# Attention and expert layer: key tiles in groups of two, and the reciprocal of the denominators turned back into PSUM

## What was changed

The nine key tiles of a head are taken in groups of two: two score tiles with up to four chunk-max matmuls around them, then two PV tiles. The denominators are summed behind the PV tiles of the third group. The second transpose of the reciprocal writes into the PSUM buffer of the denominators, and the output products read it there. The query split of VectorE comes ahead of the inversion, ScalarE's rounding of queries and keys and its copy of PV take other places, and the maxima are turned so that each block of 32 queries of all five tiles lies on one partition.

```diff
-        rden = sb("rden", [P, QB, 32], fp32, attn)
-        neg_max = sb("neg_max", [P, 32], fp32r, attn)
-        max_turned = sb("max_turned", [P, 2, 32], fp32r, attn)
+        neg_max = sb("neg_max", [P, QT], fp32r, attn)
+        max_turned = sb("max_turned", [P, 2, QT * 32], fp32r, attn)
...
+        CHUNKS = [range(0, 4), range(4, 8), range(8, 12), range(12, NX), range(0)]
+        VALUES = [[(1, 6), (1, 7)], [(1, 8)], [(0, 0), (0, 1)], [(0, 2), (0, 3)], [(0, 4), (0, 5)]]
...
                 for b in range(4):
-                    sp.dma_start(row[:, :, b, :], max_turned[32 * b:32 * b + QT, n % 2, :].bitcast(fp32)
-                                 ).then_inc(row_set[n % 2], 16)
+                    sp.dma_start(row[:, :, b, :], max_turned[32 * b:32 * b + 1, n % 2, :].bitcast(fp32).rearrange(
+                        "o (j c) -> o j c", c=32)).then_inc(row_set[n % 2], 16)
...
-                    if t == 2:
+                    if t == 3:
                         copy_pv(n - 1)
-                    if t == 3:
+                    if t == 4:
                         round_w(n - FIRST_PIECE)
-                    if t == 4:
-                        round_k(n + 2, 0)
...
                     if t == 5:
-                        round_k(n + 2, 1)
-                    if t == 6:
                         round_q(n + 2)
+                    if t in (6, 7):
+                        round_k(n + 2, t - 6)
...
-                nc.vector.transpose(max_turned[:, n % 2, :].bitcast(fp32),
-                                    neg_max[:, :].bitcast(fp32)).then_inc(max_ready, 1)
+                nc.vector.transpose(max_turned[:, n % 2, :].bitcast(fp32).rearrange("p (j c) -> p j c", c=32),
+                                    neg_max[:, :].bitcast(fp32).unsqueeze(2).to_broadcast([P, QT, 32])
+                                    ).then_inc(max_ready, 1)
...
-                nc.vector.transpose(rden[:, :, :], rden_col[:, :].unsqueeze(2).to_broadcast([P, QB, 32])
+                nc.vector.transpose(den_ps[:, 0:QH].rearrange("p (b c) -> p b c", c=32), rden_col[:, :].unsqueeze(2).to_broadcast([P, QB, 32])
                                     ).then_inc(rden_ready, 1)
...
-                        rden[rows, :, :].rearrange("p b c -> p (b c)"), ALU.mult)
+                        den_ps[rows, 0:QH], ALU.mult)
...
             for n in range(-2, HEADS):
-                for j in range(QT):
-                    for c in range(CH):
-                        reduce_scores(n + 1, CH * j + c)
-                    if j < 2:
-                        split_k(n + 1, j)
+                for i, chunks in enumerate(CHUNKS):
+                    for o in chunks:
+                        reduce_scores(n + 1, o)
+                    if i < 2:
+                        split_k(n + 1, i)
                 finish_max(n + 1)
+                split_q(n + 2)
                 invert_den(n - 1)
                 store_x(n - 1)
                 if n == HEADS - 1:
                     max_of_h(0)
-                split_q(n + 2)
...
-                    pe.wait_ge(den_read, n)
+                    pe.wait_ge(x_stored, n)
...
-            VALUES = {3: (0,), 4: (1,), 5: (2, 3), 6: (4,), 7: (5,), 8: (6,)}
             for n in range(-2, HEADS):
-                for t in range(KT):
-                    score(n, t)
-                    if t < QT:
-                        score_for_max(n + 1, CH * t)
-                    if t < 2:
-                        weigh_values(n - 1, KT - 2 + t)
-                    for e in VALUES.get(t, ()):
-                        weigh_values(n, e)
-                    if t < QT:
-                        score_for_max(n + 1, CH * t + 1)
-                        score_for_max(n + 1, CH * t + 2)
-                    if t == 5:
-                        sum_p(n - 1)
-                    if n == HEADS - 1 and t >= 1:
-                        project_in(0, (t - 1) // 4, range((t - 1) % 4, (t - 1) % 4 + 1))
-            weigh_values(HEADS - 1, KT - 2)
-            weigh_values(HEADS - 1, KT - 1)
+                for i, chunks in enumerate(CHUNKS):
+                    for o in chunks[0:2]:
+                        score_for_max(n + 1, o)
+                    score(n, 2 * i)
+                    for o in chunks[2:3]:
+                        score_for_max(n + 1, o)
+                    if 2 * i + 1 < KT:
+                        score(n, 2 * i + 1)
+                    for o in chunks[3:]:
+                        score_for_max(n + 1, o)
+                    if n == HEADS - 1 and i < 4:
+                        project_in(0, i // 2, range(i % 2 * 2, i % 2 * 2 + 2))
+                    for back, t in VALUES[i]:
+                        weigh_values(n - back, t)
+                    if i == 2:
+                        sum_p(n - 1)
+            for back, t in VALUES[0] + VALUES[1]:
+                weigh_values(HEADS - back, t)
```

More of the change, by code:

```diff
@@ L328, in round_q @@
                     act.wait_ge(scored, KT * (n - 2))
-                nc.scalar.activation(q_both[:, n % 3, :], q_sum[:, n % 2, :], ACT.Copy).then_inc(q_rounded, 1)
+                nc.scalar.activation(q_both[:, n % 3, 0:SQ], q_sum[:, n % 2, :], ACT.Copy).then_inc(q_rounded, 1)
             def place_q(n):
@@ L336, in place_q @@
                     act.wait_ge(scored, KT * (n - 1))
-                nc.scalar.activation(q_row[0:D, n % 2, 0:SQ], q_both[0:D, n % 3, :].bitcast(fp32),
+                nc.scalar.activation(q_row[0:D, n % 2, 0:SQ], q_both[0:D, n % 3, 0:SQ].bitcast(fp32),
                                      ACT.Copy).then_inc(q_placed, 1)
@@ L421, in _ @@
             nc.vector.memset(k_low[D:ROW, :, :].bitcast(fp32), 1.0)
-            nc.vector.memset(chunk_max[:, :, :], 0.0)
-            nc.vector.memset(neg_max[:, :].bitcast(fp32), 0.0).then_inc(fills, 1)
+            nc.vector.memset(chunk_max[:, :, :], 0.0).then_inc(fills, 1)
             dve.wait_ge(fills, 1)
@@ L439, in finish_max @@
                 dve.wait_ge(smax_reduced, NX * (n + 1))
-                nc.vector.reduce_max(neg_max[:, 0:QT], chunk_max[:, :, :], AX.X, negate=True).then_inc(max_found, 1)
+                nc.vector.reduce_max(neg_max[:, :], chunk_max[:, :, :], AX.X, negate=True).then_inc(max_found, 1)
                 dve.wait_ge(max_found, n + 1)
@@ L460, in split_q @@
                 dve.wait_ge(q_rounded, n + 1)
-                low = q_both[D:P, n % 3, :]
+                low = q_both[D:P, n % 3, 0:SQ]
                 nc.vector.tensor_tensor(low, q_sum[D:P, n % 2, :], low.bitcast(fp32),
@@ L680, in _ @@
                 elif m == 1:
-                    pe.wait_ge(den_read, HEADS)
+                    pe.wait_ge(x_stored, HEADS)
                 else:
```

## The computation

```python
# q, k, v: (4, 8, 1152, 64) fp32
q_pool = q.reshape(B, H, S // 2, 2, D).mean(axis=3)          # 576 queries a head
scores = D ** -0.5 * np.matmul(q_pool, k.transpose(0, 1, 3, 2))
scores = scores - np.max(scores, axis=-1, keepdims=True)
attn = np.exp(scores)
attn = attn / (np.sum(attn, axis=-1, keepdims=True) + 1e-09)
x = np.matmul(attn, v)                                       # then to (2304, 512)
h = x @ w_in                                                 # w_in: (512, 1024)
e = np.exp(h - h.max(-1, keepdims=True))
solu = h * e / (e.sum(-1, keepdims=True) + 1e-9)
ln = (solu - mu) / np.sqrt(var + 1e-06) * g_ln
out = ln @ w_out                                             # w_out: (1024, 512)
```

## Where the time went without the edit

| what | value |
|---|---|
| time, median of 3 | 858.8 us (858.55 to 858.96) |
| the profiled execution | 855.89 us |
| its span | 854.1 us |
| TensorE matmul busy | 769.4 us, 90% |
| VectorE busy | 593.1 us, 69% |
| ScalarE busy | 342.5 us, 40% |
| GpSimd busy | 412.6 us, 48% |
| granted TensorE clock | 0.99 of full speed |
| share of the chain that ended last | TensorE 75%, VectorE 14%, issue 8% |
| maxima found (L440) of two heads running | at 300.22 and at 318.77 us: 18.55 us a head |
| in the chain: one chunk-max matmul, the eight denominator matmuls | 0.17 us, 0.97 us |
| GpSimd addition to `p_sum` (L254), mean | 1419 ns |

### One profiled run, no edit

The page is one execution under the profiler, slowest core; times in us unless marked ns, Lnnn a source line. Parts: engine busy times, 40 slices in busy tenths (PEclk is TensorE's granted clock), DMA queues, the critical chain, the costliest instruction groups (busy, mean ns, idle before and its releaser), DMA issues.

```text
span 854.1 us, 11455 instructions
## 1 busy us (share of the span) xinstructions
PE 769.4 (90%) x4048; PEld 506.8 (59%) x4048; DVE 593.1 (69%) x1042; ACT 342.5 (40%) x573; POOL 412.6 (48%) x307
## 2 busy tenths in 40 slices
PE   4798989999898999989899998989969999999997
PEld 1555555555555555555555555555548888888885
DVE  6567887778788778778877778787356555555553
ACT  2254444444444544444444444444332222322322
POOL 1375566667566776555666555566622111111110
PEclk9999999999999999999999999999989999999999
DMA  5224223222222222222232222210200000000000
GB/s 193 69 85 182 70 72 109 70 70 96 72 70 78 103 70 70 85 83 70 72 107 72 70 75 93 70 56 1 99 0 13 25 25 26 13 25 25 25 25 25
DMA packets 18183, 56.91 MB, mean 67 GB/s; under 512 B 3280, under 2 KB 3280, under 8 KB 17872
## 3 DMA queue, kind: packets, MB, share of 16 engines
q1 hardware_dynamic: 18128, 56.19, 19.5%
HBM read 51.38 MB, written 4.72 MB: 66 GB/s over the span
## 4 chain that ended last, share of the span: by engine, by line
PE 75%; DVE 14%; issue 8%; DMA 1%; POOL 1%; SPq 0%; ACT 0%; POOLq 0%
PE pv_ps L603 18%; PE smax_ps L590 13%; PE h_ps L639 11%; PE y_ps L692 10%; PE st_ps L574 10%; PE st_ps L575 7%; DVE chunk_max L433 7%; DVE k_low L454 5%; PE den_ps L617 4%; PE zt_ps L674 2%; DMA k_raw<-in_k 1%; POOL p_sum L254 0%; DVE u_sb L509 0%; SPq L199 0%; DMA q_row<-max_turned 0%
## 5 line engine op out<-in xcount | busy, mean ns | idle before, releaser
L311 ACT ACTIVATE p_ring<-st_ps 128x576 f32<-128x576 f32 x288 | 187.7, 652 | 343.8 <-PE st_ps L575 341.1
L254 POOL TENSOR_TENSOR p_sum<-p_sum,p_ring 128x576 f32<-128x576 f32 x192 | 272.4, 1419 | 96.7 <-ACT p_ring L311 88.3
L433 DVE TENSOR_REDUCE chunk_max<-smax_ps 128x1 f32<-128x384 f32 (+1 forms) x480 | 251.3, 550 | 80.8 <-PE smax_ps L590 74.1
L590 PE MATMUL smax_ps<-k_high,q_both 128*128 128x384 f32 (+1 forms) x480 | 179.9, 414 | 64.6 <-DVE chunk_max L433 31.6
L603 PE MATMUL pv_ps<-p_ring,v_sb 128*64 128x288 f32 x1152 | 198.1, 432 | 0.0
L574 PE MATMUL st_ps<-q_both,k_high 128*128 128x288 f32 x576 | 178.4, 323 | 5.1 <-DMA q_row<-max_turned 5.1
L590 PEld LDWEIGHTS smax_ps<-k_high,q_both 128*128 128x128 f32 (+1 forms) x480 | 81.6, 185 | 163.5 <-issue 90.7
L575 PE MATMUL st_ps<-q_row,k_low 65*128 65x288 f32 x576 | 165.5, 301 | 0.0
L574 PEld LDWEIGHTS st_ps<-q_both,k_high 128*128 128x128 f32 x576 | 111.0, 193 | 61.3 <-issue 59.8
L250 POOL TENSOR_TENSOR p_sum<-p_ring 128x576 f32<-128x576 f32 x32 | 52.1, 1628 | 141.4 <-ACT p_ring L311 141.4
L575 PEld LDWEIGHTS st_ps<-q_row,k_low 65*128 65x128 f32 x576 | 111.3, 193 | 0.3
(11 more groups left out here) (55 smaller groups left out, 734.3 us busy)
## 6 DMA issues: line engine op xcount, KB each, us to landing
q_raw<-in_q SPq DMA_DIRECT2D x32, 576.0 KB, 3.8
k_raw<-in_k SPq DMA_DIRECT2D x32, 576.0 KB, 3.8
v_sb<-in_v SPq DMA_DIRECT2D x32, 288.0 KB, 4.1
out<-y_sb SPq DMA_DIRECT2D x18, 256.0 KB, 2.0
q_row<-max_turned SPq DMA_DIRECT2D x128, 0.6 KB
w_in_raw<-in_w_in SPq DMA_DIRECT2D x1, 2048.0 KB, 7.7
w_out_raw<-in_w_out SPq DMA_DIRECT2D x1, 2048.0 KB, 9.2
g_sb<-in_g_ln SPq DMA_DIRECT2D x1, 4.0 KB, 7.4
```

Of the source, the lines that this page charges most:

```text
L254: nc.gpsimd.tensor_tensor(total, total, p_ring[:, g % RING, :], ALU.add).then_inc(p_summed, 1)
L311: nc.scalar.activation(p_ring[:, g % RING, :].rearrange("p (g c) -> p g c", g=2), st_ps[g % 2][:, :, 0:QH], ACT.Exp, scale=SM_SCALE).then_ ...
L433: nc.vector.reduce_max(chunk_max[0:rows, j, c:c + 1], smax_ps[i % 2][0:rows, 0:CW], AX.X).then_inc(smax_reduced, 1)
L590: nc.tensor.matmul(smax_ps[i % 2][0:rows, 0:CW], q_both[:, n % 3, j * P:j * P + rows], k_high[:, n % 3, c * CW:(c + 1) * CW], start=True, ...
```

## Measured

The kernel now needs 0.55% more time.

The changed kernel takes 864.18 us (median of 8 runs, 862.06 to 866.09) against 858.88 us before (8 runs beside it): ratio 1.0055, 95% interval 1.004 to 1.0071.

What follows compares the result with a forecast made beforehand. It took TensorE as the busiest engine in attention, also waiting for VectorE. Per head 1.05 + 3.1 - 1.1 - 0.7 = 2.35 us, over 31 heads 73 us, from 858.8 to 786 us; 766 to 825 in 8 of 10 cases.

Steps and rivals of the forecast that it cites:

- fewer turns between score and PV matmuls: TensorE in each attention head: eight turns between kinds of matmul become five, at 0.35 us each, 1.05 us less.
- wait for the row of maxima: Maxima reach the score row by a DMA of 5.13 us; only 4.05 us of work follows: about 1.1 us new wait a head.
- The key splits meet GpSimd: 0.7 us: VectorE's key splits in each head: 0.7 us a head allowed as loss for those that meet GpSimd's additions.
- the way to end slower: Three splits each wait 1.4 us for GpSimd, row's wait 3 us: 7.2 us against 4.15 won, about 950 us; slower 0.05.
- Most of the 3.1 us of waits goes: TensorE's waits in a head, 18.55 us against 15.5 summed tightly: most should go, counted as 3.1 us won.
- a tight sum of TensorE's work: One head's score tiles, PV tiles, chunk-max matmuls, denominators and eight turns added without waits: 15.5 us.
- The products fall to 0.92 us: Output product pair, 3.10 us while GpSimd adds: near 0.92 always with the reciprocal in PSUM, query split 2.2 us sooner.
- The other terms of TensorE: In each head: group of two PV tiles 1.19 us, turns 1.05 us less, new wait for the row about 1.1 us.

## Looking back

### Why the prediction was wrong

The prediction was 786 us, from a head shorter by 2.35 us: 1.05 us of fewer turns between score and PV matmuls, 3.1 us of waits gone, 1.1 us of wait for the row of maxima and 0.7 us of key splits given back. The kernel came to 864.2 us, 0.27 us more a head (18.63 to 18.90 us).

**Main cause.** The new order moves VectorE's operations against GpSimd's additions, and VectorE, fuller than before, lies on the path. With GpSimd's additions cut to 8 columns the changed kernel takes 816.4 us and the kernel before 831.9 us. So their full length costs 48 us in the new order and 26 us in the old; this difference of 22 us is more than the 15.5 us that the new order gains without them (single runs; they price the meeting together with whatever the additions' own length costs, but the changed kernel's chain that ended last has no addition of GpSimd between 200 and 500 us). A second cause is as large: the new place of the denominators makes VectorE wait, which costs 30.6 us (below). Taking away either alone makes the changed kernel faster than the kernel before; both together were not tried.

**"The key splits meet GpSimd: 0.7 us" is the term most mis-sized.** Two key splits took 1.76 us each for 0.75, the query split 1.28 for 0.75, and the addition of 1e-9 to nine columns (`den_eps`) 0.75 for 0.25: 3.0 us of VectorE's time a head. The prediction priced 0.7 us for the key splits, nothing for `den_eps`, and named all three splits only as the way to end slower. The timeline of before had shown the key splits beginning 0.4 us ahead of an addition and in a gap between two; that a new order could lose these places was to be read there.

**"Most of the 3.1 us of waits goes" failed.** The 3.1 us was what a tight sum of TensorE's work, 15.5 us, left of a head of 18.55 us. But in the profile of before TensorE's matmuls are busy 16.87 us of such a head, so only 1.7 us of it was idle time that could go. And the sum took TensorE's work as the floor and did not lay VectorE's work beside it. After the change TensorE is busy 15.65 of 18.81 us: its idle time rose to 3.2 us a head. VectorE is busy 168.1 of 200 us for 158.1, and has 39% of the chain that ended last for 14%. TensorE's idle ahead of the chunk maxes stayed (30.0 us for 28.0 between 200 and 500 us), 29.5 us of it now behind VectorE's reductions. A new wait also came that the prediction lacked: with the denominators behind the two PV tiles of the third group VectorE idles 1.85 us a head for chunk 12, the first of the last three. With the denominators one group earlier that is 0.88 us and the kernel takes 833.6 us, 30.6 us less. This move alone would have made the change faster than the kernel before.

**"The products fall to 0.92 us" was right, and its worth was counted in the wrong place.** With the reciprocal in PSUM alone, in the old order, the pair takes 0.91 us in the midst of GpSimd's additions and the kernel takes 829.6 us, 3.3% less. In the new order the products come in GpSimd's pause: with the reciprocal back in SBUF they take 453 ns each too, and the kernel takes 862.0 us, as with the whole change (intervals 1.004 to 1.0074 and 1.004 to 1.0071). The gain forecast for this part was real in the old order and absent in the new. Given the PSUM reciprocal, the order cost about 35 us.

**The other terms of TensorE held.** Two PV tiles took 1.19 us, and the first score of a head waited 1.15 us for the row where 1.1 was forecast. For fewer turns between score and PV matmuls 1.05 us was forecast, and TensorE's busy time a head fell by 1.2 us (16.87 to 15.65). But what TensorE no longer had to do, it waited. Even with short additions the new order took only 0.5 us a head less than the old: there the first score still waited 1.20 us for the row, and the DMAs of the row lay on the chain that ended last.

**The clock explains little of the difference.** The changed kernel shows a granted clock of 0.95 from 60 to 200 us where the kernel before had 1.00. The seven heads from 58.71 to 192.04 us took 19.05 us each, those at the full clock 18.80 us, and the last six are slow again; over all heads that makes some 3 us. But in the kernel before two heads, at a granted clock of 0.91, took 19.89 us for 18.6, which is 2.6 us. So the two kernels lose nearly the same to it.

How much of the 3.0 us each of the stretched operations costs by itself is open. With both key splits moved ahead of the reductions they fell to 0.75 us each, but a head at the full clock took 18.41 us for 18.80, since TensorE then waited 1.71 us for the first reduction; and at a granted clock of 0.78 to 0.88 a head took 20.6 us, so that kernel took 898.8 us.

By the Trainium skill, SBUF — State Buffer, section "Who interferes with whom", a VectorE instruction with two SBUF inputs contends with a GpSimd instruction that reads SBUF, and one with at most one SBUF input, outside what the page calls the 2-port modes, does not. By the Trainium skill, SBUF — State Buffer, section "Summary: rules for kernel authors", the second of the two to issue waits until the first has finished. The traces agree: with both operands in SBUF the product takes up to 1.69 us among additions of 1.42 us and about 0.45 without them, and with one operand in PSUM it takes 445 to 459 ns in the old order too, where it stands among the additions. A key split that began 0.03 us behind an addition took 1.99 us. `den_eps` has a single SBUF input and was held as well (0.75 us for 0.17); in which mode it ran no run here shows.

### What to carry to other kernels

Before a reordering, write down for each VectorE operation with two operands in SBUF, and for small ones like `den_eps`, what GpSimd does at that moment, before and after: an order can owe its time to such places. Add up every engine's work of the new period, not only of the one that was busiest, and look for what each queue has to pass before the matmul that another engine waits for. Try the parts of a change alone: here one was worth 3.3% by itself and nothing beside the other.

### What the runs showed of the hardware

A VectorE operation of nine columns (`den_eps`, 0.17 us when GpSimd's additions are cut to 8 columns) took 0.75 us when GpSimd was adding, and ended when the addition did (307.85 and 307.82 us). Reductions and products that read PSUM kept their length beside GpSimd: 0.55 us and 0.45 us. So did the transpose of the maxima, with one operand in SBUF: 0.35 us beside an addition and with the additions cut alike. The holding goes both ways: the addition that began while the query split ran (at 306.08 us) took 1.74 us for 1.42.

TensorE's clock gave way without any long stop. In the kernel with the key splits moved ahead its single waits between 60 and 600 us were 2.2 us at most, yet the granted clock was 0.90, 0.91 and 0.89 of the full 2.4 GHz in the three long stretches from 60 to 600 us, against 1.00 and 0.99 before. That is a mixture of the two levels, 2.4 and 1.2 GHz. Ahead of such stretches TensorE had stood idle 1.2 us for the row and 1.7 us for the first reduction, close to each other in each head.
